# Attention and two MLPs on one core: values in two groups of 288 queries, scores ahead of values, first splits moved up

## The chip, the core and the metric

The kernel runs on one core of a Trainium2 chip. The time is that of one execution on the device in microseconds. One execution was profiled. The engines are named TensorE (PE in the profile, its weight loads PEld), VectorE (DVE), ScalarE (ACT), GpSimd (POOL) and SyncE (SP), which here issues the DMAs.

## What is computed

```python
# attention: q, k, v (2, 8, 1152, 64), queries averaged in pairs -> 576 per head
q_pool = q.reshape(B, H, S // 2, 2, D).mean(axis=3)
scores = (q_pool @ k^T) / sqrt(64)
attn   = exp(scores - max) / (sum(exp(scores - max)) + 1e-9)
x      = (attn @ v) -> 1152 tokens x 512
# first MLP, 512 -> 2048 -> 512
h = x @ w_in;  x = maximum(0.01 * h, h) @ w_out
# second MLP
h = x @ w_in;  y = (h * tanh(log(1 + exp(h)))) @ w_out
```

## The kernel before

**Attention.** The 16 heads are worked off as 8 pairs. The queries of a pair (2 x 576) are cut in nine tiles of 128, 72 tiles in all; one tile in nine, the mixed one, holds 64 queries of either head. Scores of a tile are 128 x 1152, in four PSUM banks (0 to 3), of which there is one set. Each score is the sum of three products of high and low parts (`PARTS`), and the 64 channels of a head fill half of TensorE's rows; the two halves of the keys run on the two halves of the rows. So `scores` (line 691) has 12 matmuls, 24 for the mixed tile (t = 7), which needs both heads. `row_max` (line 530, VectorE) copies a tile's scores to `prob` and takes their extreme, `exp` (389, ScalarE) follows, `guard_sum` and `reciprocal` (543, 548, VectorE), `normalise` (333, GpSimd).

`transpose` (line 707) turns the 128 x 1152 probabilities by 18 transposes on half the rows each, into banks 4 to 6; `copy_of_first` (538, VectorE) and `copy_of_last` (397 and 399, ScalarE) carry them to `pT_wide` (queries of tiles 0 to 5 of a pair, 384 per head, held twice) or `pT_narrow` (the rest, 192 per head, held once). `values` (line 726) multiplies with v into bank 7, for nine key tiles of 128 (KT = 9), both heads, over all 128 rows; a group of values is the 384 or the 192 queries of each head of a pair. A matmul of `values` is in plain fp32 and is two instructions in the trace. `copy_of_values` (555) carries a group to `x_sum`, and `hi_of_x` (404) and `lo_of_x` (327) split it for the MLP.

**The order** is written out by hand. All engines go through steps; in step s TensorE issues the transposes of tile s - 4 (`LATE`), a slice of the values given by the table `VALUES` (group, first and last key tile, how many pairs late) or, where there is none, four warm-up matmuls on all rows (`keep_warm`, line 655), and then the scores of tile s. VectorE in step s takes the row maximum of tile s - 1, the copy of s - 4 and the sums of s - 2. Five steps follow the 72 tiles, in which the rest of the values is made (`LAST_VALUES`); among them stand the first three `up` units.

**First pair.** `first_k_hi` and `first_k_lo` split the keys of head 0 ahead of the loop and of head 1 in step 1; GpSimd makes head 1's queries (lines 286 to 290, `first_pair_B`). The scores of tile 3 are the first to read head 1.

**MLPs.** A unit is 384 tokens by 128 hidden channels, 48 units to a layer. `up` (line 749) and `down` (line 780) have 12 matmuls of 384 columns each; TensorE runs up 3 units (`LAG`) ahead of down. In the first layer `slope` (447, ScalarE) and `split_leaky` (578, 582, 584, VectorE) stand between them. `slope` of unit 0 waits for the last group of values (line 445), as g_raw and the buffers beside it share memory with the attention's. The first `down` waits for the copy of the last group, as its banks are 4 to 7. ScalarE and GpSimd split the weights beside this (`split_w_hi` 420, `split_w_lo` 339).

Of the kernel before, what the change touches and what calls it, by code (L numbers as in the profile page):

```python
# [10 lines left out]
P = 128  # L11


def attention_two_mlps(nc, q, k, v, w, out):
# [11 lines left out]

    NPAIR, _, _, HK = k.shape
    S = 2 * HK
    D = P // 2
# [11 lines left out]
    WIDE, NARROW = 384, 192  # L41
# [14 lines left out]
    with ExitStack() as whole:  # L56
# [32 lines left out]
        pT_wide = sb(attn, "pT_wide", [P, KT, 2, 2, WIDE])  # L89
        pT_narrow = sb(attn, "pT_narrow", [P, KT, 2, NARROW])  # L90
# [3 lines left out]
        w_st = sb(whole, "w_st", [P, NF, 2, FW], F32R)  # L94
        g_hi = sb(whole, "g_hi", [P, NG, BLK], F32R)
        g_lo = sb(whole, "g_lo", [P, NG, BLK], F32R)
        g_raw = sb(whole, "g_raw", [P, 3, BLK])
        expo = sb(whole, "expo", [P, 2, BLK])
        numer = sb(whole, "numer", [P, 2, BLK])
        denom = sb(whole, "denom", [P, BLK])  # L100
# [27 lines left out]

        def half_at(tile, h):

            pair, t = divmod(tile, PT)
            if t < 6:
                c = t % 3 * P + h * D
                return pT_wide[:, :, pair % 2, t // 3, c:c + D]
            if t == 7:
                return pT_narrow[:, :, h, P:P + D]
            return pT_narrow[:, :, (t - 6) // 2, h * D:h * D + D]

        def ninth_at(tile):

            pair, t = divmod(tile, PT)
            if t < 6:
                return pT_wide[:, KT - 1, pair % 2, t // 3, t % 3 * P:t % 3 * P + P]
            if t == 7:
                return pT_narrow[:, KT - 1, :, P:P + D]
            return pT_narrow[:, KT - 1, (t - 6) // 2, 0:P]
# [3 lines left out]

        def ninth_bank():
            return ps[:, 6, 0:P]

        def groups_over(tile):

            pair, t = divmod(tile, PT)
            return max(2 * pair - 3, 0) if t < 6 else 2 * pair

        def group(g):

            return g // 2, g % 2 * WIDE, (WIDE, NARROW)[g % 2]


        VALUES = [(1, 6, 9, 2), (0, 0, 2, 1), (0, 2, 3, 1), (0, 3, 5, 1), (0, 5, 6, 1), (0, 6, 8, 1), (0, 8, 9, 1),
                  (1, 0, 3, 1), (1, 3, 6, 1)]

        LAST_VALUES = [(1, 6, 9, 2), (0, 0, 3, 1), (0, 3, 6, 1), (0, 6, 9, 1), (1, 0, 9, 1)]
        STEPS = TILES + len(LAST_VALUES)

        def values_at(step):  # L170
            part, a, b, late = VALUES[step % PT] if step < TILES else LAST_VALUES[step - TILES]
# [202 lines left out]
        def _(act):  # L374
# [50 lines left out]
            for step in range(STEPS):  # L425
# [5 lines left out]
                if step == 1:  # L431
                    first_k_hi(1)
# [390 lines left out]
```

## Time and profile before

| | us |
|---|---|
| median of 3 runs | 642.7 (642.29 to 646.49) |
| the profiled execution | 641.98 |
| its span, first to last instruction | 640.2 |
| TensorE busy | 623.1 (97%) |
| VectorE busy | 445.3 (70%) |
| ScalarE busy | 319.1 (50%) |
| GpSimd busy | 245.0 (38%) |
| mean granted TensorE clock | 0.997 |

A busy TensorE is not one at its peak: matmuls overlap, and the profile models their ends. The starts of instructions are what can be subtracted. A weight load (PEld) goes ahead of each matmul, and a row of the timeline merges neighbours of one line (x12 is twelve of them); its first number is the start, its second the time from start to end. What stands in brackets is how long the engine was idle before the row and what released it; "issue" is time in which it waited for nothing that the profile shows.

### The profile page before, as it was taken

The page shows a single profiled execution, that of the slowest core. Times are in us where ns is not written, and L with a number is a line of the kernel's source. Part 1 is how long each engine was busy: PE and PEld are TensorE (multiplying, and loading weights), DVE is VectorE, ACT ScalarE, POOL GpSimd, SP SyncE. Part 2 cuts the span into 40 slices and gives each one's busy share as a digit, 9 for nine tenths or more (in the row PEclk, how much of TensorE's full clock was granted, in tenths as well). Part 3 has the DMA queues.
Part 4 walks back from the last instruction along what each step waited for, and adds up shares of the span by engine and source line. Part 5 has one row for each costly group of instructions (what it writes and reads, how often), then busy time and mean ns, then how long its engine had stood idle before and what let it go on. Part 6 is the DMA issues. An engine that isn't in the chain of part 4 may idle for free.

```text
span 640.2 us, 13007 instructions
## 1 busy us (share of the span) xinstructions
PE 623.1 (97%) x5244; PEld 567.9 (89%) x5244; DVE 445.3 (70%) x878; ACT 319.1 (50%) x595; POOL 245.0 (38%) x202
## 2 busy tenths in 40 slices
PE   7999999999999989999999999998999999999996
PEld 6967677677677679999999999998999999999996
DVE  4787888887787458534333356659988888888886
ACT  3777877777878533212111133336544554454542
POOL 3877867878778669400000036664000000000000
PEclk9999999999999989999999999999999999999999
DMA  6844435435313035300000013331000100000001
GB/s 173 259 128 136 109 92 144 110 109 150 101 50 100 33 101 189 105 2 1 2 0 1 1 33 132 131 101 33 2 1 1 50 1 2 1 17 34 0 1 50
DMA packets 16365, 42.97 MB, mean 67 GB/s; under 512 B 1841, under 2 KB 3377, under 8 KB 16305
## 3 DMA queue, kind: packets, MB, share of 16 engines
q1 hardware_dynamic: 16304, 42.15, 22.0%
q8 instruction: 41, 0.67, 0.4%
q14 instruction: 20, 0.16, 0.1%
HBM read 31.52 MB, written 2.36 MB: 53 GB/s over the span
## 4 chain that ended last, share of the span: by engine, by line
PE 89%; DVE 5%; issue 4%; ACT 1%; POOL 0%; POOLq 0%; ACTq 0%
PE ps L749 31%; PE ps L780 30%; PE ps L691 12%; PE ps L726 10%; PE ps L707 4%; DVE prob L530 2%; PE ps L650 1%; PE ps L655 1%; DVE numer L595 1%; DVE g_lo L601 0%; DVE numer L593 0%; DVE numer L614 0%; DVE expo L611 0%; DVE g_raw L617 0%; DVE g_lo L584 0%
## 5 line engine op out<-in xcount | busy, mean ns | idle before, releaser
L780 PE MATMUL ps<-g_hi,w_st 128*128 128x384 f32 x768 | 212.3, 337 | 7.0 <-DVE x_lo L623 2.8
L749 PE MATMUL ps<-x_hi,w_st 128*128 128x384 f32 x768 | 213.2, 339 | 0.0
L780 PEld LDWEIGHTS ps<-g_hi,w_st 128*128 128x128 f32 x768 | 141.0, 189 | 8.5 <-issue 3.1
L339 POOL TENSOR_TENSOR w_st<-w_raw,w_st 128x512 fp32r<-128x512 f32 x64 | 89.2, 1416 | 142.3 <-ACT w_st L420 142.3
L749 PEld LDWEIGHTS ps<-x_hi,w_st 128*128 128x128 f32 x768 | 140.7, 188 | 1.5 <-issue 1.5
L749 PE MATMUL ps<-x_lo,w_st 128*128 128x384 f32 x384 | 129.9, 338 | 0.0
L780 PE MATMUL ps<-g_lo,w_st 128*128 128x384 f32 x384 | 129.2, 336 | 0.0
L530 DVE TENSOR_SCALAR_CACHE_REDUCE prob<-ps 128x1152 f32<-128x1152 f32 x72 | 97.7, 1356 | 38.0 <-PE ps L691 38.0
L333 POOL TENSOR_SCALAR prob<-prob,recip 128x1152 f32<-128x1152 f32 x72 | 88.8, 1234 | 43.0 <-DVE recip L548 42.7
L691 PEld LDWEIGHTS ps<-k_st,q_st 64*128 64x128 f32 x960 | 66.0, 184 | 38.8 <-DVE prob L530 30.6
L389 ACT ACTIVATE prob<-prob,negmax 128x1152 f32<-128x1152 f32 x72 | 90.7, 1260 | 11.3 <-DVE prob L530 6.4
L447 ACT ACTIVATE g_raw<-ps 128x384 f32<-128x384 f32 x48 | 23.6, 491 | 138.7 <-PE ps L749 138.7
L578 DVE TENSOR_TENSOR g_raw<-ps,g_raw 128x384 f32<-128x384 f32 x48 | 26.7, 557 | 89.3 <-ACT g_raw L447 89.3
L691 PE MATMUL ps<-k_st,q_st 64*128 64x288 f32 x960 | 83.0, 307 | 5.2 <-DVE prob L530 2.7
L780 PEld LDWEIGHTS ps<-g_lo,w_st 128*128 128x128 f32 x384 | 72.5, 189 | 0.0
L749 PEld LDWEIGHTS ps<-x_lo,w_st 128*128 128x128 f32 x384 | 72.2, 188 | 0.0
L726 PE MATMUL ps<-pT_wide,v_all 128*64 128x384 f32 x288 | 56.4, 502 | 0.0
L454 ACT ACTIVATE expo<-ps 128x384 f32<-128x384 f32 x48 | 23.6, 492 | 63.5 <-PE ps L749 60.4
L707 PE MATMUL ps<-ident,prob 64*128 64x64 f32 x1296 | 51.9, 222 | 0.4 <-DVE pT_wide L538 0.4
L707 PEld LDWEIGHTS ps<-ident,prob 64*128 64x128 f32 x1296 | 50.8, 138 | 1.6 <-issue 1.6
L584 DVE TENSOR_TENSOR g_lo<-g_raw,g_hi 128x384 fp32r<-128x384 f32 x48 | 50.9, 1059 | 1.6
L460 ACT ACTIVATE expo<-numer,two 128x384 f32<-128x384 f32 x48 | 29.7, 619 | 35.2 <-DVE numer L595 35.2
(57 smaller groups left out, 640.1 us busy)
## 6 DMA issues: line engine op xcount, KB each, us to landing
w_raw<-in_w_dram SPq DMA_DIRECT2D x32, 512.0 KB, 3.5
q_st<-q_raw SPq DMA_DIRECT2D x28, 288.0 KB, 4.8
k_raw<-in_k_dram SPq DMA_DIRECT2D x16, 288.0 KB, 3.2
v_all<-in_v_dram SPq DMA_DIRECT2D x16, 288.0 KB, 3.1
q_raw<-in_q_dram SPq DMA_DIRECT2D x7, 576.0 KB, 3.7
out_dram<-y_out SPq DMA_DIRECT2D x12, 192.0 KB, 2.0
q_raw<-in_q_dram SPq DMA_DIRECT2D x2, 288.0 KB, 4.6
q_first<-in_q_dram SPq DMA_DIRECT2D x2, 288.0 KB, 6.6
```

Of the source, the lines that this page charges most:

```text
L333: pool.tensor_scalar(p, p, recip[:, tile % NS:tile % NS + 1], 1.0, ALU.mult, ALU.mult)\
L339: pool.tensor_tensor(w_slot(1, u % NF, c.start, c.stop), w_raw[:, u % NR, c], w_slot(0, u % NF, c.start, c.stop).bitcast(F32), ALU.subtrac ...
L389: act.activation(p, p, ACT.Exp, bias=negmax[:, s], scale=-1.0, accum_out=rowsum[:, s])\
L460: act.activation(e, numer[:, m % 2, :], ACT.Ln, bias=two[:, :]).then_inc(log_done, 1)
L530: dve.tensor_scalar(prob[:, s, :].rearrange("p (c n) -> p c n", c=4), score_banks(), -QSCALE, None, ALU.mult, ALU.min, accum_out=negmax[:, ...
L578: dve.tensor_tensor(g, up_bank(u), g, ALU.max).then_inc(leaky_done, 1)
L584: dve.tensor_tensor(g_lo[:, u % NG, :], g, g_hi[:, u % NG, :].bitcast(F32), ALU.subtract)\
L691: last = pe.matmul(ps[:, 2 * half + piece, 0:PIECE], q_st[r, n % 2, a, col:col + P], k_st[r, n % 2, hh, b, c:c + PIECE], start=(i == 0), s ...
L707: last = pe.transpose(to, prob[r, tile % NS, kt * P:kt * P + P], ident[r, r])
L726: last = pe.matmul(ps[hh * D:hh * D + D, 7, 0:width], v_all[:, (2 * n + hh) % 4, kt, :], moving, start=(kt == 0), stop=(kt == KT - 1))
L749: last = pe.matmul(up_bank(u), w_slot(a, ft, kt * P, kt * P + P), (x_hi, x_lo)[b][:, kt, tokens(bk)], start=(kt == 0 and n == 0), stop=(kt ...
L780: last = pe.matmul(down_bank(dt), w_slot(a, ft, DM + dt * P, DM + dt * P + P), (g_hi, g_lo)[b][:, u % NG, :], start=(ft == 0 and n == 0), ...
```

## The change

- **Groups.** Both groups of a pair have 288 queries per head (`GQ`). The tiles get new places: 0 to 3 and half of the mixed tile, now t = 4, make the first group, the other half and tiles 5 to 8 the second. The host lays the queries out for it. `pT_wide` and `pT_narrow` become one `pT`, each group held once, and `groups_over` gives what a copy into it waits for.
- **Head 1** is first read by tile 2, not 3.
- **Order.** TensorE issues transposes, scores, values in a step. The table of values is new: two key tiles in most steps, three in one, one in one. VectorE's loop is written with the row maximum of tile s at the end of step s, where it was that of s - 1 at the head.
- **First pair.** ScalarE's split of head 1's keys stands ahead of the first exponential.
- **Drain.** up 0 stands ahead of the values in its step; slopes and splits of units 0 to 2 stand ahead of the copy of the last group and of `hi_of_x(7)`. `slope` no longer waits for the last values: expo, numer and denom are put ahead of g_hi, g_lo and g_raw in memory, which are then clear of `pT`. ScalarE's casts of weights 6 to 8 follow on each other behind them.

```diff
-        pT_wide = sb(attn, "pT_wide", [P, KT, 2, 2, WIDE])
-        pT_narrow = sb(attn, "pT_narrow", [P, KT, 2, NARROW])
+        pT = sb(attn, "pT", [P, KT, 2, 2, GQ])
...
+        PLACE = {0: (0, 0, 0), 1: (0, 0, P), 2: (0, 1, 0), 3: (0, 1, P),
+                 5: (1, 0, 0), 6: (1, 0, P), 7: (1, 1, 0), 8: (1, 1, P)}
+        MIXED = 4
...
-            return max(2 * pair - 3, 0) if t < 6 else 2 * pair
+            return max(2 * pair - 1, 0) if t < MIXED else 2 * pair
...
-        VALUES = [(1, 6, 9, 2), (0, 0, 2, 1), (0, 2, 3, 1), (0, 3, 5, 1), (0, 5, 6, 1), (0, 6, 8, 1), (0, 8, 9, 1),
-                  (1, 0, 3, 1), (1, 3, 6, 1)]
-
-        LAST_VALUES = [(1, 6, 9, 2), (0, 0, 3, 1), (0, 3, 6, 1), (0, 6, 9, 1), (1, 0, 9, 1)]
+        VALUES = [(0, 1, 3, 1), (0, 3, 5, 1), (0, 5, 7, 1), (0, 7, 9, 1), (1, 0, 2, 1), (1, 2, 4, 1), (1, 4, 6, 1),
+                  (1, 6, 9, 1), (0, 0, 1, 0)]
+
+        LAST_VALUES = [(0, 1, 4, 1), (0, 4, 7, 1), (0, 7, 9, 1), None, (1, 0, 9, 1)]
...
-                if step == 1:
+                if step == 0:
                     first_k_hi(1)
...
-            hi_of_x(NPAIR - 1)
 
             def slope(u):
                 act.wait_ge(up_ready, u + 1)
-                if u == 0:
-                    act.wait_ge(pv_done, GROUPS)
                 if u >= 3:
                     act.wait_ge(g_lo_done, u - 2)
                 act.mul(g_raw[:, u % 3, :], up_bank(u), 0.01).then_inc(slope_done, 1)
+
+            for u in range(LAG):
+                slope(u)
+            hi_of_x(NPAIR - 1)
...
             for step in range(STEPS):
-                if 0 <= step - 1 < TILES:
-                    row_max(step - 1)
-                if step == 1:
-                    first_k_lo(1)
                 if 0 <= step - LATE < TILES:
                     copy_of_first(step - LATE)
                 if 0 <= step - 2 < TILES:
                     guard_sum(step - 2)
                     reciprocal(step - 2)
-                if group_ended(step) is not None:
+                if step < TILES:
+                    row_max(step)
+                if step == 0:
+                    first_k_lo(1)
+                if group_ended(step) is not None and step < STEPS - 1:
                     copy_of_values(group_ended(step))
...
+            for u in range(LAG):
+                split_leaky(u)
+            copy_of_values(GROUPS - 1)
...
             for step in range(STEPS):
                 if 0 <= step - LATE < TILES:
                     transpose(step - LATE)
-                if step == STEPS - 1:
-                    up(LAG - 1)
+                if step < TILES:
+                    scores(step)
+                if step >= STEPS - LAG:
+                    up(step - STEPS + LAG)
                 if values_at(step) is not None:
                     values(*values_at(step))
-                elif 1 <= step < TILES:
+                elif step < TILES:
                     keep_warm()
-                if step < TILES:
-                    scores(step)
-                if STEPS - LAG <= step < STEPS - 1:
-                    up(step - STEPS + LAG)
```

TensorE's queue in the second pair, before: transposes (`prob`), values (`pT_wide`, `pT_narrow`), scores (`k_st,q_st`), from the transposes that precede the first wide values.

```order
27 L707 MATMUL ps<-ident,prob 128x64 x18
28 L726 MATMUL ps<-pT_wide,v_all 64x384 x4
29 L691 MATMUL ps<-k_st,q_st 128x288 x12
30 L707 MATMUL ps<-ident,prob 128x64 x18
31 L726 MATMUL ps<-pT_wide,v_all 64x384 x2
32 L691 MATMUL ps<-k_st,q_st 128x288 x12
...
46 L726 MATMUL ps<-pT_narrow,v_all 64x192 x6
47 L691 MATMUL ps<-k_st,q_st 128x288 x24
```

The same queue after, from the scores of the first pair's last tile.

```order
23 L704 MATMUL ps<-k_st,q_st 128x288 x12
24 L738 MATMUL ps<-pT,v_all 64x288 x2
25 L720 MATMUL ps<-ident,prob 128x64 x18
26 L704 MATMUL ps<-k_st,q_st 128x288 x12
27 L738 MATMUL ps<-pT,v_all 64x288 x4
...
38 L704 MATMUL ps<-k_st,q_st 128x288 x24
...
48 L738 MATMUL ps<-pT,v_all 64x288 x6
```

Values stood behind transposes and stand behind scores; a step with 2 or 4 of them, each of 384 columns, became one with 4 of 288 in most steps.

VectorE's queue at the end of the attention, before: copies of values (`x_sum`), then the leaky splits of units 0 and 1.

```order
309 L538 COPY pT_narrow<-ps 128x8x64 x2
310 L555 COPY x_sum<-ps 128x384
311 L555 COPY x_sum<-ps 128x192
312 L578 TENSOR_TENSOR g_raw<-ps,g_raw 128x384
313 L582 CAST g_hi<-g_raw 128x384
314 L584 TENSOR_TENSOR g_lo<-g_raw,g_hi 128x384
```

VectorE's queue there after.

```order
310 L564 COPY x_sum<-ps 128x288
311 L547 COPY pT<-ps 128x8x64
312 L587 TENSOR_TENSOR g_raw<-ps,g_raw 128x384
313 L591 CAST g_hi<-g_raw 128x384
314 L593 TENSOR_TENSOR g_lo<-g_raw,g_hi 128x384
...
321 L564 COPY x_sum<-ps 128x288
```

The last copy of values moved from ahead of the first split to behind the third.

ScalarE's queue there after: slopes (`g_raw`), the high part of the last x, weight casts (`w_st`).

```order
233 L452 ACTIVATE g_raw<-ps 128x384 x3
234 L412 CAST x_hi<-x_sum 128x576
235 L428 CAST w_st<-w_raw 128x1024 x3
236 L452 ACTIVATE g_raw<-ps 128x384
```

Before, `x_hi` came first, and slopes and casts took turns from unit 0 on.

## Rows read from the trace of the kernel before

**Rows 1.** The page, part 4: the chain that ended last, by engine and by line.
```profile
PE 89%; DVE 5%; issue 4%; ACT 1%; POOL 0%; POOLq 0%; ACTq 0%
PE ps L749 31%; PE ps L780 30%; PE ps L691 12%; PE ps L726 10%; PE ps L707 4%; DVE prob L530 2%; PE ps L650 1%; PE ps L655 1%; DVE numer L595 1%; DVE g_lo L601 0%; DVE numer L593 0%; DVE numer L614 0%; DVE expo L611 0%; DVE g_raw L617 0%; DVE g_lo L584 0%
```

**Rows 2.** Timeline of a step with narrow values: start us, us, engine, line, instruction.
```profile
132.80 0.82 PEld L691 LDWEIGHTS ps<-k_st,q_st 64*128 64x128 f32 x12 [0.28 <-DVE prob L530]
...
133.57 0.71 PEld L707 LDWEIGHTS ps<-ident,prob 64*128 64x128 f32 x18
...
133.91 1.36 DVE L530 TENSOR_SCALAR_CACHE_REDUCE prob<-ps 128x1152 f32<-128x1152 f32 x1 [0.45 <-PE ps L691]
134.35 0.85 PEld L726 LDWEIGHTS ps<-pT_narrow,v_all 128*64 128x64 f32 x12
...
135.48 0.82 PEld L691 LDWEIGHTS ps<-k_st,q_st 64*128 64x128 f32 x12 [0.28 <-issue]
...
135.97 0.17 DVE L548 RECIPROCAL recip<-rowsum 128x1 f32<-128x1 f32 x1
```

**Rows 3.** Timeline, score loads of steps with one and two wide key tiles.
```profile
138.46 0.83 PEld L691 LDWEIGHTS ps<-k_st,q_st 64*128 64x128 f32 x12 [0.60 <-DVE prob L530]
...
140.99 0.83 PEld L691 LDWEIGHTS ps<-k_st,q_st 64*128 64x128 f32 x12 [0.78 <-DVE prob L530]
...
143.98 0.83 PEld L691 LDWEIGHTS ps<-k_st,q_st 64*128 64x128 f32 x12 [0.60 <-issue]
```

**Rows 4.** Timeline, the mixed tile of one pair and of the next.
```profile
129.33 1.63 PEld L691 LDWEIGHTS ps<-k_st,q_st 64*128 64x128 f32 x24 [0.28 <-DVE prob L530]
...
130.90 0.71 PEld L707 LDWEIGHTS ps<-ident,prob 64*128 64x128 f32 x18
...
154.70 1.62 PEld L691 LDWEIGHTS ps<-k_st,q_st 64*128 64x128 f32 x24 [0.28 <-DVE prob L530]
```

**Rows 5.** Timeline of the first pair: scores, warm-up on all rows, GpSimd's queries.
```profile
10.78 0.86 PEld L691 LDWEIGHTS ps<-k_st,q_st 64*128 64x128 f32 x12 [0.62 <-issue]
...
11.80 0.97 PEld L655 LDWEIGHTS ps<-ident 128*128 128x128 f32 x8 [0.17 <-issue]
...
12.92 1.78 POOL L290 TENSOR_TENSOR q_st<-q_first,q_st 128x576 fp32r<-128x576 f32 x1
...
14.77 0.83 PEld L691 LDWEIGHTS ps<-k_st,q_st 64*128 64x128 f32 x12 [2.00 <-DVE prob L530]
...
15.76 0.97 PEld L655 LDWEIGHTS ps<-ident 128*128 128x128 f32 x8 [0.17 <-issue]
...
21.58 0.97 PEld L655 LDWEIGHTS ps<-ident 128*128 128x128 f32 x8
...
22.67 0.83 PEld L691 LDWEIGHTS ps<-k_st,q_st 64*128 64x128 f32 x12
```

**Rows 6.** Timeline of the drain: last scores, last nine key tiles, the next up unit.
```profile
208.90 0.82 PEld L691 LDWEIGHTS ps<-k_st,q_st 64*128 64x128 f32 x12 [0.28 <-DVE prob L530]
...
227.20 2.80 PEld L726 LDWEIGHTS ps<-pT_narrow,v_all 128*64 128x64 f32 x36 [0.26 <-issue]
...
230.28 0.44 PE L749 MATMUL ps<-x_hi,w_st 128*128 128x384 f32 x1
```

**Rows 7.** Groups by line with shapes apart: ScalarE's weight casts (busy us, mean ns | idle before).
```profile
L420 ACT CAST w_st<-w_raw 128x1024 fp32r<-128x1024 f32 x32 | 33.3, 1041 | 4.5 <-DMA w_raw<-in_w_dram 4.5
```

**Rows 8.** Timeline of the first MLP units: two leaky splits, the second up unit.
```profile
231.88 0.56 DVE L578 TENSOR_TENSOR g_raw<-ps,g_raw 128x384 f32<-128x384 f32 x1 [1.13 <-ACT g_raw L447]
...
234.65 0.54 DVE L578 TENSOR_TENSOR g_raw<-ps,g_raw 128x384 f32<-128x384 f32 x1
...
238.44 0.43 PE L749 MATMUL ps<-x_hi,w_st 128*128 128x384 f32 x1
```

**Rows 9.** The chain that ended last, in order of time: start us, us, steady units.
```profile
242.89 2.12 PE ps L749 x12
245.01 2.08 PE ps L780 x12
```

**Rows 10.** Busy time by stretch: us, PE, PEld, DVE, ACT, POOL, granted clock, DMA.
```profile
236.00:238.00 2.00, 2.00 (x8) 2.00 (x7) 1.97 (x3) 0.00 (x0) 2.00 (x2) 0.50 0.51 141
```

More of the change, by code:

```diff
@@ L139, in ninth_at @@
-        def ninth_at(tile):
[L141 to L146, printed above, removed]
+            if tile % PT == MIXED:
+                return pT[:, 0:KT - 1, :, h, 2 * P:GQ]
+            g, head, c = PLACE[tile % PT]
+            return pT[:, 0:KT - 1, g, head, c + h * D:c + h * D + D]
@@ L148, in half_bank, with half_from, ninth_from @@
+        def ninth_at(tile):
+            if tile % PT == MIXED:
+                return pT[:, KT - 1, :, :, 2 * P:GQ]
+            g, head, c = PLACE[tile % PT]
+            return pT[:, KT - 1, g, head, c:c + P]
         def half_bank(h):
             return ps[:, 4 + h, :].rearrange("p (t n) -> p t n", t=KT - 1)
+        def half_from(tile, h):
+            return half_bank(h).rearrange("p t (g n) -> p t g n", g=2) if tile % PT == MIXED else half_bank(h)
         def ninth_bank():
             return ps[:, 6, 0:P]
+        def ninth_from(tile):
+            return ninth_bank().rearrange("p (h g n) -> p g h n", h=2, g=2) if tile % PT == MIXED else ninth_bank()
@@ L168, in attention_two_mlps @@
+        VALUES = [(0, 1, 3, 1), (0, 3, 5, 1), (0, 5, 7, 1), (0, 7, 9, 1), (1, 0, 2, 1), (1, 2, 4, 1), (1, 4, 6, 1),
+                  (1, 6, 9, 1), (0, 0, 1, 0)]
+        LAST_VALUES = [(0, 1, 4, 1), (0, 4, 7, 1), (0, 7, 9, 1), None, (1, 0, 9, 1)]
         STEPS = TILES + len(LAST_VALUES)
         def values_at(step):
-            part, a, b, late = VALUES[step % PT] if step < TILES else LAST_VALUES[step - TILES]
+            now = VALUES[step % PT] if step < TILES else LAST_VALUES[step - TILES]
+            if now is None:
+                return None
+            part, a, b, late = now
@@ L550, in copy_of_values @@
             def copy_of_values(g):
-                n, first, width = group(g)
+                n, queries = group(g)
                 dve.wait_ge(pv_done, g + 1)
@@ L554, in copy_of_values @@
                     dve.wait_ge(x_lo_done, n - 1)
-                dve.tensor_copy(x_sum[:, n % 2, first:first + width], ps[:, 7, 0:width]).then_inc(x_added, 1)
+                dve.tensor_copy(x_sum[:, n % 2, queries], ps[:, 7, 0:GQ]).then_inc(x_added, 1)
             first_k_lo(0)
@@ L677, in scores @@
                         pe.wait_ge(k_split, 4 * n)
-                heads = []
-                if t in (0, 1, 2, 6, 7):
-                    heads.append((0, (t if t < 3 else t - 3) * P))
-                if t in (3, 4, 5, 7, 8):
-                    heads.append((1, NQ if t == 7 else NQ + GAP + D + (t - 3 if t < 6 else 3) * P))
+                if t == MIXED:
+                    heads = [(0, 4 * P), (1, NQ)]
+                else:
+                    part, hh, c = PLACE[t]
+                    heads = [(hh, hh * (NQ + GAP + D) + part * 2 * P + c)]
                 if tile >= 1:
@@ L724, in values @@
                     for hh in range(2):
-                        moving = pT_narrow[:, kt, hh, :] if g % 2 else pT_wide[:, kt, n % 2, hh, :]
-                        last = pe.matmul(ps[hh * D:hh * D + D, 7, 0:width], v_all[:, (2 * n + hh) % 4, kt, :], moving,
-                                         start=(kt == 0), stop=(kt == KT - 1))
+                        last = pe.matmul(ps[hh * D:hh * D + D, 7, 0:GQ], v_all[:, (2 * n + hh) % 4, kt, :],
+                                         pT[:, kt, g % 2, hh, :], start=(kt == 0), stop=(kt == KT - 1))
                 if b == KT:
```

41 lines of the change are left out of this document (18 added, 23 removed).

## The prediction

> **What bounds the kernel now.** I read the page first: the chain of work that ended last is TensorE for 89% of the span, with four of its lines in the attention, 691, 707, 726 and 655 [rows 1]. So the question is what fills TensorE's queue in the attention, and where it stands still. The timeline of one step of a steady pair answers the first. A step issues a tile's transposes (T), a slice of the value products (V) and the next tile's scores (S). With narrow values the weight loads start at 132.80 (S), 133.57 (T), 134.35 (V) and 135.48 (the next S): 0.77 + 0.78 + 1.13 = 2.68 us [rows 2]. That S is released by "issue", not by VectorE, whose row maximum (133.91, 1.36 us) had ended at 135.27. So this step is bound by TensorE's own queue.
>
> The wide steps alternate. After one key tile of wide values S comes 2.53 us behind the S before it and did wait for VectorE (0.78 us, released by the row maximum); after two key tiles it comes 2.99 us behind [rows 3]. Hence 2.53 us is the floor of the loop scores, row maximum, scores, since there is one set of score banks. The tile that holds both heads has 24 score matmuls where others have 12; its transposes begin 1.57 us behind it, not 0.77: 0.80 us more. From one such tile to the next is 154.70 - 129.33 = 25.37 us [rows 4].
>
> **The order in a step.** Before, TensorE issues T, V, S; after, T, S, V. The same instructions are there, with the same two changes between instructions on half the array's rows (S and T) and on all rows (V), but V now stands behind S, not behind T.
>
> Behind T, V starts after 0.78 us [rows 2]. Behind S the trace has no V, but it has the warm-up matmuls, which use all rows as V does: they start 1.02 us behind S (10.78 to 11.80) and 0.99 us (14.77 to 15.76) [rows 5]. I take 1.00. T behind S costs 0.77, so this place costs 0.23 more. In return T is now followed by S, on the same half rows. That pair is not in the trace. Its upper bound is T before V, 0.78. Its likely value: behind S the next half-row load comes 0.77 - 0.82 = 0.05 us before S's own 0.82 us of loads are over [rows 2]; the same for T gives 0.71 - 0.05 = 0.66. I take 0.66.
>
> V itself: three key tiles of 192 queries took 1.13; two of 288 are the same 576 columns, so 1.13. The 36 instructions of nine narrow key tiles took 230.28 - 227.20 = 3.08 us [rows 6], which is 0.16 us for a change of mode and 0.325 for 192 columns, so 288 columns are 0.48. Three key tiles of 288 take 1.13 + 0.48 = 1.61, one takes 0.65.
>
> A step after is then 1.00 + 1.13 + 0.66 = 2.79. A pair has six of these (16.74), the mixed one (2.79 + 0.80 = 3.59), the one with three key tiles (1.00 + 1.61 + 0.66 = 3.27) and the one with a single key tile, which TensorE could do in 2.31 and the loop holds at 2.53. Sum 26.13, against 25.37: **+0.76 us a pair**, +5.3 over seven pairs. The last interval of the last pair is not run: it was 2.68 and would be 2.53, so +0.15. In the first pair warm-up stands for V: 22.67 - 21.58 = 1.09 [rows 5]. Before 0.77 + 0.78 + 1.09 = 2.64; after 1.00 + 1.09 + 0.66 = 2.75: five steps +0.55, one at the loop's 2.53, -0.1. The sum for the attention's loop is **+5.9 us**.
>
> Cover of this: S waits for the row maximum, which ends at 1.11 + 1.36 = 2.47 us behind the start of S (133.91 - 132.80 = 1.11, [rows 2]). That is 0.3 inside 2.79. The VectorE copy of T is no longer free: T is now over some 2.91 behind S (1.00 + 1.13 + the 0.78 that V waits for it now), and from a row maximum's end to the reciprocal's end, with copy and guard between, is 0.87 (135.27 to 136.14). So the next row maximum can start at 3.78, and its scores are there at 2.79 + 1.11 = 3.90. It just fits; a copy later by more than 0.4 us would begin to cost.
>
> **The first loads.** ScalarE splits head 1's keys before the first exponential. Now it stands behind it, VectorE's half of the split and with it the second row maximum come late, and the third scores start at 14.77, released by that row maximum. But tile 2 is a head 1 tile after the change, and needs GpSimd's low part of head 1's queries, which ends at 12.92 + 1.78 = 14.70 [rows 5]. The wait goes over from one to the other: 0 to -0.4 us. I take **0**.
>
> **The drain.** From the last scores (208.90) to the first up unit with nothing of the attention behind it (230.28) are 21.38 us [rows 6]. After, by TensorE's own rows: V of one key tile 0.65 and the wait for the mixed tile's copies, so the next T at 1.8; T and V of three key tiles 2.35; the same again 2.35; T, an up unit of 2.12 with its change of mode, V of two 1.13 make 4.0; T, two up units 5.0; nine key tiles of 288 are 9 x 0.48 + 0.16 = 4.5. That is 20.0; a tile's transposes also wait for ScalarE's copy of the tile before it, which stands behind a weight cast of 1.04 us [rows 7], as it does now: 0.4. So 20.4, **-1.0 us**. It comes of 1.44 us of value products that now lie in the loop.
>
> **The start of the MLP.** From that up unit (230.28) to the next are 238.44 - 230.28 = 8.16 us [rows 8]; the chain's steady units are 2.12 and 2.08 [rows 9], so 4.2 would do: **4.0 us are lost**: the first down unit waits for a low part that VectorE makes only after the last values, since line 445 lets no slope run before them. One split takes 234.65 - 231.88 = 2.77 us [rows 8], and in the wake of the gap the granted clock was 0.50 (the lower of its two levels, 1.2 GHz) from 236 to 238 [rows 10]. After the change three slopes and splits run beside the nine key tiles. Unit 2's up ends 4.5 us before those do, its slope and split need 3.3, then the copy of the values must end within the 2.12 us of unit 3's up. All three splits fit if none starts later than 12.6 behind the last scores: 12.6 + 3 x 2.77 = 20.9, and down is wanted at 20.4 + 2.1 = 22.5. What is queued behind on ScalarE: three weight casts now stand before slope 3, 3 x 1.04 = 3.1 us, and down 3 is wanted over 12 us later. So **-4.0 us**, no new wait.
>
> **Sum.** +5.9 + 0 - 1.0 - 4.0 = +0.9 us on the profiled execution's 641.98: 642.9. The median of the three runs is 0.7 higher than that execution. I give 643.
>
> The Trainium skill, "TensorEngine Tiling (Array Packing)", Key Properties, says that a change of tiling mode drains the TensorE. By a count of changes alone the reordering would be free, since both orders have two a step. The rows above agree that each change has a price (0.12 us behind T, 0.23 behind S); that it is the same behind both they do not.
>
> **The rivals.**
> 1. *A change of mode costs the same behind S as behind T.* V behind T costs 0.78 - 0.66 = 0.12 more than S would; put on S, 0.77 + 0.12 = 0.89. Step 2.68, pair 6 x 2.68 + 3.48 + 3.16 + 2.53 = 25.25; the loop is -0.7, the whole -5.7: 637. For it: only warm-up, which has 128 weight columns where V has 64, was seen behind S. Against it: both sightings. Chance 0.20.
> 2. *V's weights are loaded under S at no price.* Step 0.77 + 1.13 + 0.66 = 2.56, pair 24.29, loop -8.1, the whole -13.1: 629 to 630. The Trainium skill, "TensorE: Matmul & The Clock Gate", says in the part on what happens when a matmul is issued that weight loads are pulled ahead of running matmuls if their row groups don't conflict. V conflicts with both halves, so the rule does not give this case unless the background buffer takes them. Chance 0.08.
> 3. *Slower: T before S costs 0.78 as before V.* Step 2.91; eight steps of a pair carry 0.12 more, over seven pairs 6.7, and 0.6 in the first: 650 to 651. It decides from 0.76 us on: there the sum passes 1%. For it: S then waits on a semaphore of its own, as V mostly does not. Against it: S to T, which waits for three, costs no gap. Chance 0.14.
> 4. *The start of the MLP gives nothing back*, since three splits (8.3 us) and the copy of the values are in one queue and down waits for the last. It begins to cost when the first split starts after 14 us. Full loss 4.0: 647. Chance 0.08.
>
> The forecast itself has 0.50, with its own range from 638 (S to V at 0.95, T to S at 0.61) to 648. About 1% (6.4 us) is what a measurement of this kernel can tell from no change. Faster by more than that: case 2 and half of case 1, 0.18. Slower: case 3 and a little of the forecast's edge, 0.16. Within: 0.66. The range for 8 in 10 runs from 633 to 651.
>
> **What would show it.** In the timeline of a steady step: weight loads of V 1.00 behind those of S, S 0.66 behind T, S to S 2.79 and from mixed tile to mixed tile 26.1 us; S released by "issue" in all but one step of a pair. The third scores still near 14.8. From last scores to the first unit behind the values 20.4, and down 0 right behind that unit without a gap, the granted clock 1.00 there. Wrong would be: a pair under 25.4 (cases 1 or 2), row maxima waited for in each step with VectorE's copy before them (the copy is late), or a gap before down 0.

## The result and the profile after

| | before | after |
|---|---|---|
| median of 10 runs, us | 644.47 (641.57 to 646.62) | 638.43 (636.60 to 639.72) |
| profiled execution, us | 641.98 | 638.46 |
| its span, us | 640.2 | 636.7 |
| TensorE / VectorE busy | 97% / 70% | 98% / 70% |

The ratio is 0.9905 with a 95% interval of 0.9884 to 0.9926: faster by 0.95%, 6.0 us. The forecast was 643, which is no change, with a sum of +0.9 us. The time lies inside the range of 633 to 651, but the kernel became faster where the sum had it a little slower.

First the page after: the chain by engine and line, which answers to [rows 1].

```profile
PE 94%; DVE 3%; DMA 1%; issue 1%; POOL 1%; ACT 1%; SPq 0%; POOLq 0%; ACTq 0%
PE ps L761 31%; PE ps L790 30%; PE ps L738 13%; PE ps L704 11%; PE ps L720 8%; DMA q_first<-in_q_dram 1%; PE ps L668 1%; DVE numer L608 1%; DVE g_lo L614 0%; DVE numer L606 0%; DVE numer L627 0%; DVE expo L624 0%; DVE g_raw L630 0%; ACT expo L463 0%; DVE denom L621 0%
```

TensorE's part rose from 89% to 94%; a DMA of head 1's first queries is new in the chain. Then a steady step, which answers to [rows 2]: weight loads of scores (L704), values (L738) and transposes (L720), start and duration in us.

```profile
143.37 0.85 PEld L704 LDWEIGHTS ps<-k_st,q_st 64*128 64x128 f32 x12
144.38 0.68 PEld L738 LDWEIGHTS ps<-pT,v_all 128*64 128x64 f32 x8 [0.17 <-issue]
145.50 0.64 PEld L720 LDWEIGHTS ps<-ident,prob 64*128 64x128 f32 x18 [0.44 <-issue]
146.05 1.64 PEld L704 LDWEIGHTS ps<-k_st,q_st 64*128 64x128 f32 x24
```

Scores to values 1.01, values to transposes 1.12, transposes to scores 0.55: 2.68 us, the same as in the step of before. The first pair and the drain answer to [rows 5] and [rows 6], in the timeline:

```profile
12.98 1.40 POOL L299 TENSOR_TENSOR q_st<-q_first,q_st 128x576 fp32r<-128x576 f32 x1
...
14.48 1.06 PE L704 MATMUL ps<-k_st,q_st 64*128 64x288 f32 x12 [1.53 <-POOL q_st L299]
...
16.99 1.06 PE L704 MATMUL ps<-k_st,q_st 64*128 64x288 f32 x12 [0.37 <-DVE prob L539]
...
31.06 1.05 PE L704 MATMUL ps<-k_st,q_st 64*128 64x288 f32 x12
...
32.19 1.36 DVE L539 TENSOR_SCALAR_CACHE_REDUCE prob<-ps 128x1152 f32<-128x1152 f32 x1
...
33.70 1.07 PE L704 MATMUL ps<-k_st,q_st 64*128 64x288 f32 x12
...
208.89 0.84 PEld L704 LDWEIGHTS ps<-k_st,q_st 64*128 64x128 f32 x12
...
224.67 4.59 PE L738 MATMUL ps<-pT,v_all 128*64 128x288 f32 x36
...
229.19 0.44 PE L761 MATMUL ps<-x_hi,w_st 128*128 128x384 f32 x1
```

The third scores wait for GpSimd now, which makes head 1's queries. The scores at 31.06 and 33.70 are those of a step with one key tile: 2.64 us. The last scores start at 208.89, where before had 208.90; the up unit behind the values at 229.19, where before had 230.28. The start of the MLP, which answers to [rows 8] and [rows 9], and further down the change of layers, in the chain that ended last:

```profile
229.26 2.31 PE ps L761 x12
231.57 2.09 PE ps L790 x12
233.66 2.12 PE ps L761 x12
...
436.00 3.62 PE ps L790 x12
439.62 2.39 PE ps L761 x12
```

There is no gap in front of the first down unit. But at the change of layers the first two units take 3.62 and 2.39 us, where the chain of the kernel before has

```profile
441.06 2.32 PE ps L780 x12
443.38 2.12 PE ps L749 x12
```

Both stand behind nearly the same idle time of TensorE (in brackets; the change of layers in the changed kernel, then in the kernel before):

```profile
436.00 0.41 PE L790 MATMUL ps<-g_hi,w_st 128*128 128x384 f32 x1 [2.83 <-DVE x_lo L636]
...
441.06 0.41 PE L780 MATMUL ps<-g_hi,w_st 128*128 128x384 f32 x1 [2.85 <-DVE x_lo L623]
```

The stretches after it in the changed kernel (us, PE, PEld, DVE, ACT, POOL, granted clock, DMA) answer to [rows 10]:

```profile
433.00:435.00 2.00, 0.17 (x1) 0.00 (x0) 1.90 (x5) 1.97 (x4) 0.10 (x1) 1.00 0.00 0
435.00:437.00 2.00, 0.99 (x5) 1.03 (x6) 2.00 (x5) 2.00 (x6) 2.00 (x2) 0.92 0.00 0
437.00:439.00 2.00, 2.00 (x8) 2.00 (x7) 1.97 (x5) 0.84 (x3) 0.42 (x1) 0.50 0.00 0
```

The granted clock fell to 0.50 (1.2 GHz) there. Before, it fell at 236, behind the gap that is now gone. The account of the two profiled executions:

| stretch | before | after | difference | forecast |
|---|---|---|---|---|
| start to the fourth scores | 17.39 | 16.99 | -0.4 | 0 |
| from there to the last scores | 191.5 | 191.9 | +0.4 | +5.9 |
| to the up unit behind the values | 21.4 | 20.3 | -1.1 | -1.0 |
| to the next up unit | 8.16 | 4.31 | -3.9 | -4.0 |
| fall of the clock at the change of layers | 0 | 1.6 | +1.6 | 0 |

That makes -3.4 of the -3.5 us by which the spans differ. It leaves two questions: why the loop cost next to nothing, and why the medians of ten runs differ by 6.0 where the two profiles differ by 3.5.

### The profile page after: what moved, and what is told of

It reads as the page before. It is cut to its first block, busy times and chain, and to the rows that moved or that the text cites. A ratio compares the mean times of both kernels' runs of the same rounds, so it can differ in the third digit from the quotient of the medians.

```text
span 636.7 us, 13002 instructions
## 1 busy us (share of the span) xinstructions
PE 623.3 (98%) x5236; PEld 562.1 (88%) x5236; DVE 448.5 (70%) x878; ACT 312.7 (49%) x595; POOL 244.8 (38%) x202
## 4 chain that ended last, share of the span: by engine, by line
PE 94%; DVE 3%; DMA 1%; issue 1%; POOL 1%; ACT 1%; SPq 0%; POOLq 0%; ACTq 0%
PE ps L761 31%; PE ps L790 30%; PE ps L738 13%; PE ps L704 11%; PE ps L720 8%; DMA q_first<-in_q_dram 1%; PE ps L668 1%; DVE numer L608 1%; DVE g_lo L614 0%; DVE numer L606 0%; DVE numer L627 0%; DVE expo L624 0%; DVE g_raw L630 0%; ACT expo L463 0%; DVE denom L621 0%
## 5 line engine op out<-in xcount | busy, mean ns | idle before, releaser
L738 PE MATMUL ps<-pT,v_all 128*64 128x288 f32 x576 | 84.9, 418 | 1.7 <-ACT pT L407 1.7
L704 PE MATMUL ps<-k_st,q_st 64*128 64x288 f32 x960 | 82.0, 304 | 2.4 <-POOL q_st L299 1.5
L720 PEld LDWEIGHTS ps<-ident,prob 64*128 64x128 f32 x1296 | 46.1, 139 | 29.9 <-issue 23.7
L704 PEld LDWEIGHTS ps<-k_st,q_st 64*128 64x128 f32 x960 | 67.2, 186 | 3.7 <-issue 2.6
L547 DVE COPY pT<-ps 128x512 f32<-128x512 f32 x72 | 49.8, 691 | 27.7 <-PE ps L720 27.3
L406 ACT COPY pT<-ps 128x512 f32<-128x512 f32 x72 | 42.4, 588 | 53.3 <-PE ps L720 52.6
L738 PEld LDWEIGHTS ps<-pT,v_all 128*64 128x64 f32 x576 | 35.5, 136 | 28.3 <-issue 13.1
```

Source lines behind the costliest of these rows:

```text
L406: act.copy(half_at(tile, 1), half_from(tile, 1)).then_inc(last_copied, 1)
L547: dve.tensor_copy(half_at(tile, 0), half_from(tile, 0)).then_inc(first_copied, 1)
L704: last = pe.matmul(ps[:, 2 * half + piece, 0:PIECE], q_st[r, n % 2, a, col:col + P], k_st[r, n % 2, hh, b, c:c + PIECE], start=(i == 0), s ...
L720: last = pe.transpose(to, prob[r, tile % NS, kt * P:kt * P + P], ident[r, r])
L738: last = pe.matmul(ps[hh * D:hh * D + D, 7, 0:GQ], v_all[:, (2 * n + hh) % 4, kt, :], pT[:, kt, g % 2, hh, :], start=(kt == 0), stop=(kt = ...
```

## The experiments

Where a run is given with its granted clock, that is the mean over the execution. The mean tells how often the clock fell: profiles without a fall have 0.999 or 1.00, those with one have 0.997, those with two (e6_k_late, e9_tvs_288_copy_first) 0.995. Each experiment ran beside 12 to 29 executions of the kernel before, and its ratio is to those; the changed kernel's 638.4 comes from ten executions beside others, so it compares less surely with a later median than spans do at the same mean clock. The changed kernel's are 634.8 and 635.1 at 1.00 and 636.4 to 637.9 (middle 636.7) at 0.997.

**Order alone, groups of 288.** The order transposes, values, scores in the changed kernel.

```diff
+        VALUES = [(0, 0, 3, 1), (0, 3, 5, 1), (0, 5, 7, 1), (0, 7, 9, 1), (1, 0, 2, 1), (1, 2, 4, 1), (1, 4, 6, 1),
+                  (1, 6, 9, 1), None]
...
+                if values_at(step) is not None:
+                    values(*values_at(step))
+                elif 1 <= step < PT:
+                    keep_warm()
                 if step < TILES:
                     scores(step)
```

> The changed kernel with its two groups of 288 queries, but with TensorE's order of before in a step: transposes (T), values (V), scores (S). The first key tile of a pair's first group moves to the next step, so steps with three key tiles come twice in a pair and one step has none. Theory A (the order costs and gives the same: values behind scores cost 0.23 us more than behind transposes, scores behind transposes 0.22 less than values there): a step with two key tiles takes 0.78 + 1.12 + 0.77 = 2.67 us, as in the changed kernel's trace (2.68); the pair takes 2 x 3.16 + 6 x 2.68 + 0.80 + 2.53 = 25.7 us, 0.4 more than the changed kernel's 25.4 because of the uneven table, the whole 2.5 us more than the changed kernel. Theory B (the new order is what pays for the groups of 288): a step with two key tiles takes 2.8 us or more, the pair over 26.4.

Measured 650.27 us, ratio to before 1.0133 (1.0098 to 1.0168). A pair takes 27.25 us, more than either theory said. The timeline of weight loads:

```profile
148.31 0.83 PEld L704 LDWEIGHTS ps<-k_st,q_st 64*128 64x128 f32 x12 [0.44 <-issue]
149.08 0.71 PEld L720 LDWEIGHTS ps<-ident,prob 64*128 64x128 f32 x18
149.86 0.68 PEld L738 LDWEIGHTS ps<-pT,v_all 128*64 128x64 f32 x8
150.98 0.82 PEld L704 LDWEIGHTS ps<-k_st,q_st 64*128 64x128 f32 x12 [0.44 <-DVE prob L539]
151.75 0.71 PEld L720 LDWEIGHTS ps<-ident,prob 64*128 64x128 f32 x18
153.94 0.71 PEld L738 LDWEIGHTS ps<-pT,v_all 128*64 128x64 f32 x8 [1.48 <-issue]
155.09 1.09 PEld L704 LDWEIGHTS ps<-k_st,q_st 64*128 64x128 f32 x16 [0.44 <-issue]
```

The ordinary step is 0.77 + 0.78 + 1.12 = 2.67, as theory A had it. One step in nine takes 4.1: values wait 1.48 us at the start of the second group, whose bank VectorE empties behind a row maximum. The edit made that stall. So it went again with the copy ahead of the row maximum.

```diff
+                if group_ended(step) is not None and step < STEPS - 1:
+                    copy_of_values(group_ended(step))
                 if step < TILES:
                     row_max(step)
```

> As e1_tvs_288 (groups of 288, TensorE's order transposes, values, scores), but VectorE copies a finished group of values ahead of the row maximum, where it stood before the change, so that the next group need not wait for bank 7 (the step of 4.1 us in e1_tvs_288's trace). Theory A (the order is neutral, its stall was that copy): the step of 4.1 us becomes 2.7, the pair 25.9 us, 0.5 above the changed kernel's, the whole 3.5 us above it: 642. Theory B (groups of 288 need the new order): the pair stays at 26.5 us or more.

Measured 640.14 us, ratio 0.9955 (0.9934 to 0.9976). The pair takes 25.64 us, its steps of two key tiles 2.67. Theory A holds: the old order with groups of 288 is 0.2 us a pair longer than the new (25.41), which the uneven table accounts for (2 x 3.16 + 5 x 2.67 + 3.46 + 2.52 = 25.65). The 3.5 us of the expectation were too many: two executions at a clock of 1.00 have spans of 636.8 and 637.9, those at 0.997 have 637.5 to 638.1, which is 0.9 to 2.4 us above the changed kernel. The new order makes no step shorter. It came with the even table, whose single key tile belongs to the transposes of its own step; whether the old order could run that table was not tried.

**Order alone, groups of 384 and 192.**

```diff
                 if step < TILES:
                     scores(step)
+                if values_at(step) is not None:
+                    values(*values_at(step))
+                elif step < TILES:
+                    keep_warm()
```

> The kernel before with only TensorE's order in a step changed to transposes, scores, values; a copy of a finished group stands behind the next row maximum on VectorE so that it delays none. Groups of 384 and 192 queries, drain and first pair are those of before. Theory A: scores to values 1.01, transposes to scores 0.56; a step with two wide key tiles 1.01 + 1.44 + 0.56 = 3.01 us, with one 2.53 (loop of scores and row maximum), with narrow values 2.7; the pair stays at 25.4 and the time within 0.3% of before. Theory B (the order alone is a gain or a loss): the pair is shorter or longer by over 0.3 us, the time by over 2 us.

Measured 647.38 us, ratio 1.0091 (1.0058 to 1.0124): more than the 0.3% that theory A allowed, and so the loss of theory B. The timeline of weight loads of two steps:

```profile
142.76 0.64 PEld L708 LDWEIGHTS ps<-ident,prob 64*128 64x128 f32 x18 [0.60 <-issue]
143.31 0.85 PEld L692 LDWEIGHTS ps<-k_st,q_st 64*128 64x128 f32 x12
144.33 0.20 PEld L727 LDWEIGHTS ps<-pT_wide,v_all 128*64 128x64 f32 x4 [0.17 <-issue]
145.12 0.64 PEld L708 LDWEIGHTS ps<-ident,prob 64*128 64x128 f32 x18 [0.60 <-issue]
145.96 0.86 PEld L692 LDWEIGHTS ps<-k_st,q_st 64*128 64x128 f32 x12 [0.20 <-issue]
```

Scores to values are 1.02 and transposes to scores 0.55 here too. But behind one wide key tile the scores follow after 0.84, not 0.55, and that step takes up to 2.65 where it took 2.53 [rows 3]. A pair takes 25.7 us, 0.35 more than before, which makes 2.5 us over seven. So the order is neutral where TensorE's own queue sets the step, and costs 0.1 us where the loop through the row maximum sets it. The other runs say the same: the loop's step takes 2.64 in the changed kernel and 2.52 in e9_tvs_288_copy_first. What in the order lengthens that loop was not tried. The rest of the 5 us is mostly the clock: the one execution at 0.997 has a span of 642.5, and the seven of the kernel before beside it at that clock have 639.2 to 640.9, about 2.6 less, while the other three had 0.995 and 0.992. The fall of this profile is in its first pair.

**Late slopes.** The first three slopes and splits behind the last values again.

```diff
+                if u == 0:
+                    act.wait_ge(pv_done, GROUPS)
...
-            for u in range(LAG):
-                split_leaky(u)
             copy_of_values(GROUPS - 1)
```

> The changed kernel with the first slopes and leaky splits put back behind the last values and behind the copy of the last group, and slopes and weight casts taking turns as before. Theory A: the gap in front of the first down unit is back (2.3 us idle and then the clock at 0.50 for a while), 3.9 us from the first up unit behind the values to the next steady unit. For the clock at the change of layers there are two theories: A1, each gap draws its own drop, so the drop there stays and the time is 3.9 us above the changed kernel's 638.4: 642.3; A2, only one of the two gaps has a drop in an execution, so the one at the change of layers goes and the time is 2.3 us above: 640.7. Rival B (the early slopes gave nothing, the gain came from the loop): within 1 us of the changed kernel.

Measured 641.02 us (10 runs), ratio 0.9970 (0.9943 to 0.9998), 2.6 us above the changed kernel's median, which is not far from A2's 2.3. But neither A1 nor A2 is right. Its profile has the idle time and no fall at all. In the chain, from the last split of unit 0 on:

```profile
231.84 1.51 DVE g_lo L593
...
233.40 2.39 PE ps L788 x12
235.79 2.12 PE ps L759 x12
```

and in the stretches behind it the clock is 1.00:

```profile
232.00:234.00 2.00, 0.60 (x3) 0.60 (x4) 1.97 (x3) 2.00 (x4) 2.00 (x2) 1.00 0.00 0
234.00:236.00 2.00, 2.00 (x14) 2.00 (x13) 1.97 (x2) 0.46 (x2) 2.00 (x3) 1.00 0.22 53
```

The ten executions had clocks of 1.00 (spans 637.3 to 637.5, four), 0.997 (638.5, one), 0.995 (640.0 to 641.6, four) and 0.992 (642.1, one). So the same program runs with no fall or with several. At 1.00 the late slopes cost 637.4 - 635.0 = 2.4 us: the idle time alone. And five of the ten had 0.995 or less, where none of the changed kernel's ten was under 0.997: with the gap its falls are back, in some executions.

**The gap at the change of layers filled.**

```diff
+                pe.wait_ge(gate_done, 1)
+                for _ in range(12):
+                    pe.matmul(ps[:, 0, 0:P], ident[:, :], ident[:, :], start=True, stop=True)
```

> The changed kernel with twelve matmuls of the identity (128 columns, result not used) put between the up unit and the down unit where TensorE stands idle for 2.83 us at the change of layers. Theory A: the idle time draws the fall of the granted clock to 0.50 that follows it, and the fall costs 3.62 - 2.32 + 2.39 - 2.12 = 1.6 us; with the gap filled the clock stays at 1.00 and the time is 1.6 us below the changed kernel's 638.4: 636.8. Theory B: the fall has another cause, or the filling delays the first down unit by as much: no difference.

Measured 638.05 us, ratio 0.9932 (0.9907 to 0.9957): no gain that can be told. The wait that was 2.83 us is 0.2, and the fall did not come there. It came in the first pair:

```profile
14.00:16.00 2.00, 1.53 (x13) 1.29 (x14) 0.14 (x1) 0.16 (x2) 1.91 (x3) 0.76 0.96 255
16.00:18.00 2.00, 2.00 (x10) 1.77 (x12) 1.46 (x4) 0.74 (x1) 2.00 (x3) 0.50 0.99 380
```

That is behind the idle time ahead of the third scores, which was 2.00 us here and 1.53 in the changed kernel's profile, where no fall followed it:

```profile
14.46 1.36 PE L704 MATMUL ps<-k_st,q_st 64*128 64x288 f32 x12 [2.00 <-POOL q_st L299]
```

The two kernels are the same up to there. The third scores wait for GpSimd's operations on head 1's queries, which start when their DMA has landed, 2.97 us behind the first scores here (10.68) and 2.12 there (10.32). From the first scores to the third it is 6.75 us here and 6.28 there. So next both idle times of the changed kernel were filled, and all three of the kernel before. The edit that the changed kernel got besides:

```diff
+                if step == 1:
+                    keep_warm()
+                    keep_warm()
```

> The changed kernel with identity matmuls whose result is not used in both idle times of TensorE that are not at the end: eight behind the second scores (first pair), twelve at the change of layers. Theory A: one idle time of 1.5 us or more draws one fall of the granted clock in some executions and none in others, wherever it stands; the earlier filling of one gap alone left a fall at 14 to 18 us in its profile. With both filled the granted clock is 1.00 in all executions, the span 635 and the time 636.8, with a spread under 0.5 us. Theory B: a fall comes anyway, at another place: clock 0.997 in most runs, 638.

> The kernel before with its three idle times filled in the same way: eight identity matmuls ahead of the third scores, ten ahead of the first down unit, twelve at the change of layers. Nothing else is changed. Theory A: the clock stays at 1.00, the span at 638.8 as in the one execution of the kernel before that had 1.00, the time at 640.6; so the difference to the changed kernel filled likewise (636.8) is 3.8 us and comes of waits and work alone, and what is over that in the comparison of the two kernels (6.0 us) comes of falls of the clock. Theory B: clock falls have no part in the difference: 642.5, as before.

Measured: the changed kernel filled 637.46 us (636.99 to 637.90), ratio 0.9914 (0.9888 to 0.9940); the kernel before filled 641.12 us (640.12 to 641.48, 12 runs), ratio 0.9969 (0.9950 to 0.9988). All 18 executions have a clock of 0.999 or 1.00. Theory A holds in both for the clock; the times are 0.7 and 0.5 us above what it said. The 29 runs of the kernel before beside them have 1.00 (spans 638.8 and 638.9), 0.997 (639.1 to 641.2), 0.995, 0.992 (642.6 to 643.8) and 0.989 (645.2); 14 of them have 0.992 or less. Filled against filled is 641.12 - 637.46 = 3.7 us, and the unfilled at 1.00 give 638.85 - 634.95 = 3.9. So of the 6.0 us some 3.8 are waits and work, and the other 2.2 or so go with falls of the clock, of which the changed kernel has fewer. The 2.2 is one draw: the kernel before had 644.47 in the ten runs beside the changed kernel and 642.4 to 643.5 in the four later sets. The filling gives the changed kernel no more than 1 us; at 1.00 it is 0.5 us longer than the unfilled one (635.2 to 635.7 against 634.8 and 635.1).

**The first split alone**, taken back in the changed kernel and made in the kernel before.

```diff
-                if step == 0:
+                if step == 1:
                     first_k_hi(1)
```

> The changed kernel with ScalarE's split of head 1's keys put back behind the first exponential. Theory A: VectorE's half of that split and the second row maximum come 1.1 us later, the third scores start at 14.8 instead of 14.45 us, and the 0.3 us stay in the span to the end: 638.7. Rival B: the moved split was worth the 1.4 us that it waited: 639.8. Rival C: nothing, as the loop takes the 0.3 us up.

Measured 639.22 us, ratio 0.9939 (0.9919 to 0.9960). That lies between theory A and rival B and does not decide between them, nor against rival C: the three executions at a clock of 0.997 have spans of 636.8 to 637.4, within the 636.4 to 637.9 of the changed kernel. The profile is one of the other two (0.995) and shows more than theory A. The timeline:

```profile
12.81 1.88 DVE L530 TENSOR_TENSOR k_st<-k_raw,k_st 128x576 fp32r<-128x576 f32 x1 [1.98 <-ACT k_st L388]
14.04 1.91 POOL L306 TENSOR_TENSOR q_sum<-q_raw 128x576 f32<-128x576 f32 x1
14.62 1.34 DVE L539 TENSOR_SCALAR_CACHE_REDUCE prob<-ps 128x1152 f32<-128x1152 f32 x1
...
16.09 1.48 PEld L704 LDWEIGHTS ps<-k_st,q_st 64*128 64x128 f32 x12 [3.15 <-issue]
```

VectorE's split took 1.88 us (GpSimd's operation on the queries had started 0.12 us ahead of it, at 12.69), the third scores started at 16.1, and the clock fell behind 3 us without matmuls. In the kernel before:

> The kernel before with only the split of head 1's keys moved ahead of the first exponential. In it tile 2 still belongs to head 0. Theory A: VectorE's half no longer waits for ScalarE, the second row maximum starts at about 12.3 instead of 13.4 and the third scores at 13.7 instead of 14.8; the first transposes wait for the first normalisation (GpSimd, ready near 18), so half of the 1.1 us is lost again: 0.5 us faster than before. The idle time ahead of the third scores falls from 1.8 to about 0.7 us, so no fall of the clock starts there and the median falls by up to 1 us more.

Measured 643.41 us, ratio 0.9993 (0.9968 to 1.0018). The third scores start at 13.68, the fourth at 16.30, 1.1 us earlier than before. The first transposes then wait for GpSimd's first normalisation, in the timeline:

```profile
18.63 0.65 PEld L707 LDWEIGHTS ps<-ident,prob 64*128 64x128 f32 x18 [1.51 <-POOL prob L333]
```

Counted from the first scores (8.56, before 8.19), the fourth come after 7.74 us against 9.20, but the tenth after 25.9 against 25.8. The whole gain is lost again within the first pair of this profile, not half of it. In the time the move alone brings nothing that can be told; the two executions at 1.00 (638.0 and 638.6 against 638.8 and 638.9) would allow theory A's 0.5 us.

**Two tries for a faster kernel.** The first is at the change of layers: VectorE's low parts stand ahead of the gate (shown), ScalarE's high parts ahead of the guess (not shown).

```diff
+                if s >= LAG and (s - LAG) % NF == NF - 1:
+                    y_of_block((s - LAG) // NF)
                 if NM <= s - 1 < UNITS:
                     mish_gate(s - 1)
```

> The changed kernel with one move at the change of layers: ScalarE's high parts of the last block's output stand ahead of the guess of unit 50, and VectorE's low parts ahead of the gate of unit 49, so that the first down unit of the second layer no longer waits for that gate. Theory A: the 2.83 us gap shrinks to about 0.7, the next down unit waits about 1 us for the gate that is now later, and no gap is long enough to be followed by a clock of 0.50: 1.6 us from the gap and 1.6 us from the clock, 635.2 instead of 638.4. Theory B: the later gate gives the gap back at the second and third down unit: only the clock's 1.6 us or nothing is gained, 636.8 to 638.4.

Measured 639.20 us, ratio 0.9947 (0.9930 to 0.9964), slower than the changed kernel's 638.4 rather than faster (spans of 637.0 to 638.5 at 0.997, against 636.4 to 637.9). Theory B, and worse: TensorE is idle for 0.59 us ahead of the first down unit, but for 2.55 ahead of a later one (442.20), and the chain goes through the gate that was put back.

```profile
434.58 1.86 DVE x_lo L638 x4
436.44 0.47 DVE denom L623
...
436.94 1.54 DVE expo L626
...
438.50 1.54 DVE numer L629
```

Two of its operations take 1.54 us while two of GpSimd's weight splits run (436.33 to 439.62); a gate later, with GpSimd idle, the same operations take 0.56. The other try was the order of the transposes.

```diff
-                todo = ... for kt in range(KT - 1) for h in range(2)] ...
+                todo = ... for kt in range(KT - 1) for h in (1, 0)] ...
```

> The changed kernel with the 18 transposes of a tile in another order: row halves 0, 1, 0, 1 to the end, where it was 0, 0, 1, 0, 1 ... 0, 1, 1. In the changed kernel's trace scores follow transposes after 0.56 us, which the prediction had at 0.66. Theory A: the scores' first weight load, on row half 0, can start early because the last two transposes are both on half 1; with the halves in turn it starts about 0.03 us later, while the transposes lose two places where neighbours share a half and get some 0.06 us shorter: together 0.53 and a step of 2.65 instead of 2.68, over 72 steps 2 us: 636.5. Theory B: transposes run at a fixed pace whatever half they are on, the 0.56 is 18 loads at that pace, and nothing changes: 638.4.

> As e11_alternate with the fillings of e7_filled_after, but four identity matmuls behind the second scores instead of eight, so that they don't reach into the start of the third scores. Theory A: clock 1.00 in all executions, since 0.5 us of idle time is left where 1.5 us was, and the time is 1.6 us below e11_alternate's: 635. Theory B: the fillings cost as much as they save: as e11_alternate.

Measured 638.38 us (0.9922, 0.9893 to 0.9950) and 637.45 us (0.9914, 0.9887 to 0.9940). Theory B for the first: transposes to scores 0.55 to 0.56, the step 2.68. The second had 0.999 or 1.00 in all six runs with 1.1 us of idle time left ahead of the third scores, so the smaller filling does for the clock, but it comes to the same 637.5 as the full one. No version beats the changed kernel by more than these intervals.

## Why the prediction was wrong

**What failed is one term, transposes to scores: taken as 0.66, measured as 0.55 to 0.56.** It was reckoned from how the scores' loads lap into those of the transposes, with the 18 loads of the transposes at 0.71 us. But that is their span where they follow scores. Where they follow values they span 0.64 and the scores' loads lap into them by 0.09. After the change they always follow values or warm-up. The kernel before had such a place, in its drain:

```profile
214.88 0.64 PEld L707 LDWEIGHTS ps<-ident,prob 64*128 64x128 f32 x18 [0.60 <-issue]
215.59 0.20 PEld L726 LDWEIGHTS ps<-pT_wide,v_all 128*64 128x64 f32 x4
```

From these two rows the upper bound would have been 215.59 - 214.88 = 0.71 instead of 0.78, and the estimate 0.64 - 0.05 = 0.59. The sum carried the 0.10 to 0.11 us too much in each step, eight times a pair and in the first pair. That turned a loop that measured +0.4 us into one of +5.9.

**With it fell the reading of the change of mode,** that is, of going from matmuls on half the rows to matmuls on all rows. The prediction priced it at 0.12 us behind transposes and 0.23 behind scores, and said that the rows did not agree with an equal price. Measured, the two places of a step add up to the same in either order: scores to transposes and transposes to values 0.77 + 0.78 = 1.55, scores to values and transposes to scores 1.01 + 0.55 = 1.56. How much of it belongs to one change of mode depends on which neighbours are compared, as a load can start ahead of its turn: behind transposes that themselves follow values, values come after 0.71 (drain, either kernel), 0.16 more than scores do; behind scores they come 0.24 later than transposes do. What the runs show is that the sum does not change with the order (2.68 us in both, and 2.67 in e9_tvs_288_copy_first). By the Trainium skill, "TensorEngine Tiling (Array Packing)", Key Properties, a change of tiling mode drains the TensorE; both orders have two changes a step, and the trace agrees with that count.

The first rival, which had an equal price, got 0.20 where the forecast had 0.50. It had the step (2.68) to the hundredth, although its two places were off by as much in opposite directions (0.89 for 1.01, 0.66 for 0.55): an equal price gives 1.55 for the two together whatever transposes to scores is taken to be. That its total of 637 is near 638.4 is in part luck, as it has neither the longer step of the single key tile nor the falls of the clock.

**What held** (measured in brackets). Scores to values 1.00 (1.01). Two key tiles of 288 as three of 192, 1.13 (1.12). The mixed tile +0.80 (3.48 - 2.68). Drain -1.0 (-1.1, read from the two traces; no run isolates it). MLP start -4.0 (-3.9), with the three splits beside the last values. The third scores going over from VectorE to GpSimd: taken at 0, it was -0.3 of the 0 to -0.4 given, but only in this profile. Counted from the first scores they come after 6.28 us in it and after 6.75 in that of e4_fill_gap, where the kernel before has 6.58.

**What was missed besides.** The single key tile: 2.64, not 2.53. Its row maximum started 1.13 us behind its scores and the next scores 0.15 us behind the end of that, where the floor of before was taken over unchanged. And the clock: of the 4.0 us at the MLP's start 1.5 were a fall (the first down unit takes 3.86 us in the chain of the kernel before, and 2.39 in e3_late_slopes, behind the same gap without a fall). The prediction took it as part of that gap, gone with it. The runs show falls behind any of three idle times, none in some executions. In the profiled pair it only changed its place (+1.6), in the medians there are fewer. For the same reason the median of three runs from which the forecast set out, 642.7, was one draw from 641.6 to 646.6.

## What to carry to other kernels

When only the order of neighbours on TensorE changes, count the changes of mode before pricing them one by one; if the count is the same, no difference is the first guess, and here it was right. The span of a group of loads depends on what stands ahead of it (0.71 or 0.64 us here), so take it from a place with the same neighbour. An estimate that enters a sum dozens of times (here with an error of 0.10 us, some 60 times) decides the sum, and its range should be that of the forecast. And compare medians only beside the granted clock of each run: an idle time of TensorE costs itself always and a fall of the clock sometimes.

## What the runs showed of the hardware

- One fall of the granted clock to 0.50 costs 1.1 to 1.6 us here (1.6 in the chain at the change of layers; spans of 636.2 against 635.1 with the one in the first pair, in e4_fill_gap). Falls followed idle times of TensorE of 1.81 us (first pair, e2_tsv_384), 2.00 (first pair, e4_fill_gap), 2.13 (drain, before), 2.83 (change of layers, after) and 2.99 (first pair, e6_k_late), but not in each execution: the clock stayed at 1.00 behind 1.81 and 2.85 us in the kernel before's profile and behind 2.21 in that of e3_late_slopes. None followed the 1.28 to 1.53 us in the first pairs of e3_late_slopes, e1_tvs_288 and the changed kernel. What decides it stays open.
- VectorE beside GpSimd: of the two operations of 128x576 in the first pair, the one that started first kept its time and the other was stretched. VectorE's split took 0.80 us in the kernel before and 0.76 in e10_k_early_before, where it started first, and GpSimd's operation then 1.78 and 1.76. It took 1.78 in the changed kernel and 1.88 in e6_k_late, where GpSimd's had started first and took 1.43 and 1.40. Gate operations of 128x384 took 0.56 or 1.54 us. So the price of moving an instruction on one of the two engines depends on which then starts first.
- Transposes of 64 rows pass at the same pace whichever row half is next: with the halves strictly in turn the step kept its 2.68 us.
